# The last two plain blocks of the second network are computed in pairs of seven products too

### What is the reference?

```python
def reference(q, k, v, mem_k, mem_v, w_in, w_out, a, b, w1, w2, w3, w_out2):
    x = attention(q, k, v, mem_k, mem_v)       # local attention in chunks of 32; x is 3072 x 512
    # first network, 512 -> 2048 -> 512
    h = x @ w_in
    g = (a[0] + a[1]*h + a[2]*h**2 + a[3]*h**3) / (1 + |b[0]|*|h| + |b[1]|*h**2 + 1e-6)
    x2 = g @ w_out
    # second network, 512 -> 1024 -> 512
    return ((x2 @ w1) * (x2 @ w2)) @ w3 @ w_out2
```

### What does the change do?

All six blocks go in three pairs; the plain path is removed. The units are now formed in the first network, blocks 1 to 4, in 16 pieces of seven 128-column tiles: POOL makes four sums of 128 columns and the low parts (of 512 and of 384 columns), ACT the high parts. Their POOL instructions wait for `g_ready`. This replaces the two 512-column POOL instructions per piece that split the plain weights. In the first network's last block POOL, ACT and DVE form the combos of the first pair out of x blocks loaded into weight slots that have been used up. The first three products of the first pair stand at the last two `g @ w_out` steps (two before the fifteenth, one before the sixteenth), where 24 matmuls of the first plain step stood before the fifteenth. The next pair's two x blocks are loaded behind the sixth and the seventh ring load of a pair (counted from zero), where the second pair's were loaded as the first pair began.

```diff
-PLAIN = 2
 UNITS = JS
 PRODUCTS = 7
-PAIRED = (NBLK - PLAIN) // 2
+PAIRED = NBLK // 2
 TRIPLES = UNITS * PAIRED
-HALF_W = 2 * P
-UNIT = 2 * PRODUCTS * HALF_W
-MADE_IN = (0, 2, 3, 4, 5, 6, 7, 1)
+UNIT = 4 * PRODUCTS * P
+FIRST_PART = 4
+COMBO_SLOT, RING_SLOTS, LATE_SLOT = 3, (10, 12), 2
+WF_ORDER, WF_SLOTS = (0, 4, 1, 5, 2, 6, 3, 7), (14, 15, 0, 1)
+WF_IN = (3, 1, 2, 1, 1)
+FIRST_HI = {6: 0, 7: 1, 8: 3, 9: 4, 10: 5, 11: 2, 13: 6}
+FIRST_LO = {8: 0, 11: 3}
+LAST_LO = (5, 4, 6, 1)
...
+        def load_unit(i, n):
+
+            w, c = n // 2, n % 2
+            for at, k, j in ((0, 0, i + 4), (7, 2, i + 4), (1, 0, i), (3, 2, i)):
+                sp.dma_start(raw_units[n % 2][:, at, :], w_v[w][j, :, k + c, :]).then_inc(unit_raw_loaded[n % 2], 16)
+
+        sp.wait_ge(sh.raw_split, 2 * SLOTS)
+        load_unit(0, 0)
+        load_unit(0, 1)
...
+        def store_part(i, n, part):
+
+            w, c, p = n // 2, n % 2, 2 * (i * PIECES + n) + part
+            first, last = ((0, FIRST_PART), (FIRST_PART, PRODUCTS))[part]
+            hi_at, lo_at = [((2 * c + a) * PRODUCTS + first) * P for a in range(2)]
+            size = (last - first) * P
+            sp.wait_ge(unit_hi, p + 1)
+            sp.dma_start(units[2 * i + w, :, hi_at:hi_at + size],
+                         f32(unit_his_at[:, 0:last - first, :]).rearrange("p n c -> p (n c)")).then_inc(hi_stored, 16)
+            sp.wait_ge(unit_lo, p + 2)
+            sp.dma_start(units[2 * i + w, :, lo_at:lo_at + size],
+                         f32(unit_los_at[n % 2][:, first:last, :]).rearrange("p n c -> p (n c)")).then_inc(lo_stored, 16)
+
+        def pieces(i, last=False):
             for n in range(PIECES):
-                j = i * (PIECES // 2) + n // 2
-                sp.dma_start(raw[:, :].rearrange("p (k c) -> p k c", k=KC), w_v[n % 2][j, :, :, :])\
-                    .then_inc(raw_loaded, 16)
-                sp.wait_ge(raw_split, i * PIECES + n + 1)
-                sp.dma_start(bweights[j, :, (2 + 2 * (n % 2)) * BLK:(4 + 2 * (n % 2)) * BLK],
-                             f32(split[:, :, :].rearrange("p a b -> p (a b)"))).then_inc(split_stored, 16)
+                store_part(i, n, 0)
+                store_part(i, n, 1)
+                if not (last and n >= 2):
+                    sp.wait_ge(lo_stored, 32 * (i * PIECES + n) + 48)
+                    load_unit(*((i, n + 2) if n < 2 else (i + 1, n - 2)))
...
+        sp.wait_ge(y_stored, 16 * 3)
+        for u in range(2):
+            sp.wait_ge(w_out_done, (NBLK - 1) * (SLOTS - 1) + u + 1)
+            sp.dma_start(x_first[u][:, :, :, :].rearrange("p t k c -> p t (k c)"),
+                         by_tile(x2T)[:, bass.ds(u * (BLK // P), BLK // P), :]).then_inc(pair_loaded, 16)
+        sp.wait_ge(hi_stored, 16 * (2 * SLOTS + 1))
+        sp.wait_ge(lo_stored, 16 * (2 * SLOTS + 1))
...
+        def load_pair(p, n):
+
+            sp.wait_ge(combo_lo, all_combo_los(p - 1))
+            if p == 1:
                 sp.wait_ge(wf_lo_ready, JS)
+                sp.wait_ge(y_stored, 16 * (NBLK + 1))
+            x = (x_one, x_two)[n]
+            sp.dma_start(x[:, :, :, :].rearrange("p t k c -> p t (k c)"),
+                         by_tile(x2T)[:, bass.ds((2 * p + n) * (BLK // P), BLK // P), :]).then_inc(pair_loaded, 16)
+
+        def load_ring(k):
...
+                sp.wait_ge(w_out_done, (NBLK - 1) * (SLOTS - 1) + RING_SLOTS[k] + 2)
             else:
...
+        for i in range(WF_BUFS):
+            load_wf(i)
         load_ring(0)
-        store_out(0)
-        load_pair(1)
-        store_out(1)
+        load_ring(1)
+        store_x2(NBLK - 1)
+        for i in range(WF_BUFS, 2 * WF_BUFS):
+            load_wf(i)
         for k in range(2, TRIPLES):
-            if k % UNITS > 1 or k == 1:
+            p = k // UNITS
+            if k % UNITS > 1:
                 load_ring(k)
+            if k in (2, 3):
+                load_wf(2 * WF_BUFS + k - 2)
+            if k % UNITS >= UNITS - 2 and p + 1 < PAIRED:
+                load_pair(p + 1, k % UNITS - UNITS + 2)
             if k % UNITS == UNITS - 1:
-                p = k // UNITS
                 if p + 1 < PAIRED:
                     load_ring(k + 1)
                     load_ring(k + 2)
...
-        def piece_hi(i, n):
-            p = i * PIECES + n
-            pool.wait_ge(raw_loaded, p * 16 + 16)
-            pool.wait_ge(split_stored, p * 16 + 16)
-            pool.tensor_tensor(out=split[:, 0, :], in0=raw[:, :], in1=ones[:, :].broadcast_to([P, BLK]),
-                               op=ALU.mult).then_inc(raw_hi_ready, 1)
-
-        def piece_lo(i, n):
-            pool.wait_ge(raw_hi_ready, i * PIECES + n + 1)
-            pool.tensor_tensor(out=split[:, 1, :], in0=raw[:, :], in1=f32(split[:, 0, :]),
-                               op=ALU.subtract).then_inc(raw_split, 1)
-
+        def unit_sums(i, n):
+
+            u = raw_units[n % 2]
+            pool.wait_ge(unit_raw_loaded[n % 2], 64 * (2 * i + n // 2) + 64)
+            pool.wait_ge(g_ready, (i + 1) * SLOTS + 4 * n + 2)
+            pool.tensor_tensor(out=u[:, 5, :], in0=u[:, 0, :], in1=u[:, 1, :], op=ALU.subtract).then_inc(t_made, 1)
+            pool.tensor_tensor(out=u[:, 4, :], in0=u[:, 7, :], in1=u[:, 0, :], op=ALU.subtract).then_inc(t_made, 1)
+            pool.wait_ge(t_made, 4 * (i * PIECES + n) + 1)
+            pool.tensor_tensor(out=u[:, 2, :], in0=u[:, 7, :], in1=u[:, 5, :], op=ALU.subtract).then_inc(t_made, 1)
+            pool.wait_ge(t_made, 4 * (i * PIECES + n) + 3)
+            pool.tensor_tensor(out=u[:, 6, :], in0=u[:, 3, :], in1=u[:, 2, :], op=ALU.subtract).then_inc(t_made, 1)
+
+        def unit_los(i, n, part):
+
+            first, last = ((0, FIRST_PART), (FIRST_PART, PRODUCTS))[part]
+            pool.wait_ge(unit_hi, 2 * (i * PIECES + n) + part + 1)
+            pool.wait_ge(g_ready, (i + 1) * SLOTS + 4 * n + 4 + part)
+            pool.tensor_tensor(out=unit_los_at[n % 2][:, first:last, :], in0=raw_units[n % 2][:, 1 + first:1 + last, :],
+                               in1=f32(unit_his_at[:, 0:last - first, :]), op=ALU.subtract).then_inc(unit_lo, 1)
...
+                unit_sums(i, n)
+                if n == PIECES - 1:
+                    x_los(i + 2)
+                unit_los(i, n, 0)
+                unit_los(i, n, 1)
+
+        def first_sum(n, k):
+
+            pool.wait_ge(g_ready, (NBLK - 1) * SLOTS + 5 + 2 * n + k)
+            to, a, b, op = ((s_first[0][:, :, k, :], x_first[1][:, :, k, :], x_first[1][:, :, 2 + k, :], ALU.add),
+                            (x_first[1][:, :, k, :], x_first[0][:, :, k, :], x_first[1][:, :, k, :], ALU.subtract),
+                            (s_first[1][:, :, k, :], s_first[0][:, :, k, :], x_first[0][:, :, k, :], ALU.subtract),
+                            (s_one[:, :, k, :], x_first[0][:, :, 2 + k, :], s_first[1][:, :, k, :], ALU.subtract))[n]
+            made = pool.tensor_tensor(out=to, in0=a, in1=b, op=op)
+            if k == 1:
+                made.then_inc(sums_of_x, 1)
+
+        def first_lo(k):
+
+            pool.wait_ge(combo_hi, combo_his_made(0, 2))
+            pool.wait_ge(g_ready, (NBLK - 1) * SLOTS + 13 + k)
+            pool.tensor_tensor(out=in_tiles(combo(2, 1)[:, k, :]), in0=s_first[1][:, :, k, :],
+                               in1=in_tiles(f32(combo(2, 0)[:, k, :])), op=ALU.subtract).then_inc(combo_lo_pool, 1)
+
+        pool.wait_ge(pair_loaded, 32)
+        pool.wait_ge(hi_stored, 16 * (2 * SLOTS + 1))
+        pool.wait_ge(lo_stored, 16 * (2 * SLOTS + 1))
+        for n in range(4):
+            if n >= 2:
+                pool.wait_ge(sums_of_x, n - 1)
+            for k in range(2):
+                if n == 3 and k == 0:
+                    pool.wait_ge(sums_of_x, 3)
+                first_sum(n, k)
+        for k in range(2):
+            first_lo(k)
...
+        def unit_his(i, n, part):
+
+            p = (i - 1) * PIECES + n
+            first, last = ((0, FIRST_PART), (FIRST_PART, PRODUCTS))[part]
+            act.wait_ge(t_made, 4 * p + 4)
+            act.wait_ge(hi_stored, 16 * (2 * p + part) + 16)
+            act.wait_ge(unit_lo, 2 * p + part + 1)
+            nc.scalar.activation(unit_his_at[:, 0:last - first, :], raw_units[n % 2][:, 1 + first:1 + last, :], ACT.Copy)\
+                .then_inc(unit_hi, 1)
+
         with act.Fori(1, NBLK - 1) as i:
             for m in range(2, SLOTS):
                 step(i, m)
+                if m % 4 >= 2:
+                    unit_his(i, m // 4, m % 4 - 2)
...
+            step(NBLK - 1, m, last=True)
+            if m in FIRST_HI:
+                combo_his(0, FIRST_HI[m])
...
+            if m in FIRST_LO:
+                combo_los(0, FIRST_LO[m])
...
+            if k == 0:
+                dve.wait_ge(g_lo_ready, NBLK * SLOTS)
+            first_los = LAST_LO if k == 0 else ()
+            for n in first_los[0:2]:
+                combo_los(0, n)
...
-                start_ab(0, 0)
+                unit_ready(0)
```

(237 more changed lines are left out.)

178 lines of the change are left out of this document (13 added, 165 removed).

### What does the profiler show before the change?

The page is one execution under the profiler, slowest core; times in us unless marked ns, Lnnn a source line. Parts: engine busy times, 40 slices in busy tenths (PEclk is TensorE's granted clock), DMA queues, the critical chain, the costliest instruction groups (busy, mean ns, idle before and its releaser), DMA issues.

```text
span 1070.1 us, 16242 instructions
## 1 busy us (share of the span) xinstructions
PE 1055.2 (99%) x6196; PEld 872.0 (81%) x6196; DVE 798.8 (75%) x1119; ACT 598.6 (56%) x970; POOL 195.3 (18%) x158
## 2 busy tenths in 40 slices
PE   7999989999999999999999999999999999999998
PEld 6878877888888888888888888888888888888887
DVE  4159988989999999999999998944543665636660
ACT  4357877877767777866877787643523111411111
POOL 3613322211122112022121200115610100200000
PEclk9999998999999999999999999999999999999999
DMA  9969985201211201211121133469740634333412
GB/s 289 262 164 214 247 218 206 59 26 40 78 59 59 78 29 49 88 59 49 39 78 59 59 119 121 145 216 356 274 177 6 250 138 146 143 133 138 145 63 79
DMA packets 135354, 137.94 MB, mean 129 GB/s; under 512 B 90636, under 2 KB 115212, under 8 KB 130060
## 3 DMA queue, kind: packets, MB, share of 16 engines
q1 hardware_dynamic: 133580, 134.18, 39.2%
q10 hardware_dynamic: 1728, 3.15, 0.8%
HBM read 94.31 MB, written 42.99 MB: 128 GB/s over the span
## 4 chain that ended last, share of the span: by engine, by line
PE 65%; DVE 26%; issue 5%; ACT 3%; DMA 1%; ACTq 0%; SPq 0%; DVEq 0%
PE banks L1722 14%; PE banks L1617 8%; PE banks L258 8%; PE banks L1633 8%; DVE nr L1462 5%; DVE nr L1459 5%; PE banks L768 4%; DVE nr L1466 4%; PE banks L1756 4%; PE banks L1739 4%; PE banks L1649 4%; DVE g_lo L1471 4%; DVE sq L1442 3%; DVE poly L1449 3%; PE banks L787 3%
## 5 line engine op out<-in xcount | busy, mean ns | idle before, releaser
L258 PE MATMUL banks<-x_hi,weights 128*128 128x512 f32 x768 | 251.7, 390 | 0.0
L1617 PE MATMUL banks<-g_hi,weights 128*128 128x512 f32 x768 | 251.5, 389 | 0.1
L1617 PEld LDWEIGHTS banks<-g_hi,weights 128*128 128x128 f32 x768 | 144.1, 188 | 31.0 <-DVE g_lo L1471 1.0
L258 PEld LDWEIGHTS banks<-x_hi,weights 128*128 128x128 f32 x768 | 144.2, 188 | 29.9
L1722 PE MATMUL banks<-weights,ring 128*128 128x512 f32 x672 | 154.8, 389 | 0.0
L1617 PE MATMUL banks<-g_lo,weights 128*128 128x512 f32 x384 | 149.5, 389 | 0.0
L258 PE MATMUL banks<-x_lo,weights 128*128 128x512 f32 x384 | 149.4, 389 | 0.0
L1722 PEld LDWEIGHTS banks<-weights,ring 128*128 128x128 f32 x672 | 126.2, 188 | 26.2
L1244 ACT ACTIVATE g_hi<-nr 128x512 fp32r<-128x512 f32 x96 | 60.7, 632 | 86.5 <-DVE nr L1466 86.5
L1236 ACT ACTIVATE rq<-sq,ln_bias 128x512 f32<-128x512 f32 x96 | 69.8, 727 | 27.6 <-DVE sq L1442 27.2
L1462 DVE SCALAR_TENSOR_TENSOR nr<-nr,rq 128x512 f32<-128x512 f32 x96 | 82.0, 854 | 3.3
(11 more groups left out here) (125 smaller groups left out, 1680.1 us busy)
## 6 DMA issues: line engine op xcount, KB each, us to landing
ring<-second_mlp_products_dram SPq DMA_DIRECT2D x15, 1792.0 KB, 7.2
second_mlp_products_dram<-ring SPq DMA_DIRECT2D x16, 896.0 KB, 4.3
second_mlp_weights_dram<-split SPq DMA_DIRECT2D x16, 512.0 KB, 3.0
weights<-second_mlp_weights_dram SPq DMA_DIRECT2D x8, 1024.0 KB, 5.0
x_raw<-x_transposed_dram SPq DMA_DIRECT2D x7, 1024.0 KB, 4.9
v_sb<-in_v SPq DMA_DIRECT2D x44, 160.0 KB
qk_sb<-in_q SPq DMA_DIRECT2D x24, 256.0 KB, 3.7
x_transposed_dram<-y_sb SPq DMA_DIRECT2D x6, 1024.0 KB, 4.5
```

The source lines that it names most:

```text
L258: last = nc.tensor.matmul(to[:, :], slot[:, m, a, cols], x[:, c, :], start=c == 0 and n == 0, stop=c == KC - 1 and n == 2)
L1617: last = nc.tensor.matmul(bank[4 + c][:, :], slot[:, m, a, cols], g[:, m % G_BUFS, :], start=m == 0 and n == 0, stop=m == SLOTS - 1 and n ...
```

### What were the times without the change?

| | before |
|---|---|
| three runs, us | 1071.98, 1073.01, 1074.27 (median 1073.01) |
| profiled execution, its time / its span | 1072.05 / 1070.1 us |
| PE (matmul) busy | 1055.2 us, 99% |
| DVE busy | 798.8 us, 75% |
| ACT busy | 598.6 us, 56% |
| POOL busy | 195.3 us, 18% |
| chain that ended last | PE 65%, DVE 26%, issue 5%, ACT 3%, DMA 1% |
| ring load, 1792 KB | x15, median 7.2 us from issue to landing |
| `x_one` load, 1024 KB | x2, median 5.7 us from issue to landing |

### Did it help?

Change in run time: -1.1%.

The changed kernel takes 1060.9 us (median of four runs, 1059.91 to 1061.38) against 1072.51 us (four runs). The two medians are 11.6 us apart, a quotient of 0.9892. The ratio on record is 0.9886, 95% interval [0.9874, 0.9897], or 11 to 13.5 us; it is not the quotient of these medians, which lies within its interval. The profiled execution took 1060.89 us, with a span of 1059.1 us. Applied to the time that the prediction started from, the ratio on record gives 1073.01 x 0.9886 = 1060.78 us. The predicted range began at 1060.8 us: that value lies just under the edge, the median of 1060.9 just over it, 1.6 us under the predicted time.

The account below looks back on a forecast made before the run. The prediction took PE to bound the kernel wherever the change acts: 1073.0 us less 10.9 for 48 matmuls gives 1062.1, plus 0.4 for new waits makes 1062.5 us. Its range was 1060.8 to 1066.0 us.

Parts of the forecast that it names:

- main term: Matmuls in the block pairs: 48 fewer at 0.227 us each, taking 10.9 us off the path.
- the plain stage's DVE, ACT and DMA work: Work that goes with the plain stage; PE never waited for it, so its removal was said to give nothing.
- the step that failed: First network: PE was taken as busy for all of 550 to 600 us, so only removed matmuls would save time.
- one of the 16 pieces of POOL's work: First network: a piece was expected to cost DVE no more than before, about 1.8 us, despite more POOL work.
- The mechanism: First network: DVE instructions on SBUF stretch from 0.68 to 1.53 and 1.66 us beside POOL; those reading PSUM don't.
- The strongest way to the other side: First network: POOL's 16 pieces stretch DVE by 1 us more each, 16 us, giving 1078 us; slower had chance 0.04.
- The 0.4 us added for new waits: Allowance for waits around the ring load, next x blocks and POOL's sums, raising 1062.1 to 1062.5 us.
- The first load of the ring: It waits for weight slot 11, takes 7.2 us and is needed 8.2 us of matmuls later, so just fits.
- POOL's sums in the seventh unit: Sums of the next pair's x blocks, expected to meet DVE in that unit; covered by the 0.4 us for waits.
- The two x loads of the next pair: The next x blocks were expected to land a unit before their sums are needed.
- the starting time: Time of the kernel before from which the prediction subtracted its saving: 1073.0 us.
- the bare count of matmuls: Whole kernel: 1073.0 - 10.9 = 1062.1 us, before 0.4 us was added for waits.

### Why the time fell by 11.6 us, and where the prediction was off

**The main cause is the matmul count.** Three pairs in seven products need 48 matmuls fewer than two pairs and two plain blocks. PE is busy without a gap throughout the second network before and after (367.00 of 367 us from 700 to 1067 us, 365.00 of 365 us from 691 to 1056 us), at 5.44 us for 24 matmuls. The stretch from the last steps of the first network, near 686 us, to the last matmul fell from 380.81 to 369.95 us, 10.86 us; 48 x 0.2267 is 10.88. With 48 matmuls put back into the first pair and nothing else changed, it was 380.81 us again and the kernel took 1071.53 us instead of 1060.9. The prediction's main term, 48 matmuls at 0.227 us, was right, and so was its sentence that the plain stage's DVE, ACT and DMA work would give nothing.

**The remaining 0.8 us are waits of PE in the first network, and the prediction put them at nothing: this is the step that failed.** It held that PE was busy for all of 550 to 600 us, so that only the count of matmuls could matter. DVE, busy 49 of those 50 us, was in truth slower than PE by a little, drew down PE's lead over three blocks of 512 tokens and then held PE up twice, for 0.47 us until 514.08 and for 0.49 us until 601.58 us, each time for the low part of `g`. The rows on either side of the one it read showed it: PE busy 49.96 us from 500 to 550 us and 49.93 us from 600 to 650 us, with 220 matmuls each instead of 222 or 223. The chain of the kernel before, with DVE at 26% of the span, nearly all of it between 258 and 601 us, was the same sign. With nothing but POOL's waits moved in the old kernel, so that POOL works while DVE reads PSUM, five blocks of the first network took 435.20 instead of 436.02 us, the number of the changed kernel. That is read from the traces; the medians (1072.49 and 1072.78 us) are too coarse for 0.8 us.

**POOL's larger work costs DVE less, not as much.** The prediction said that one of the 16 pieces of POOL's work would cost DVE no more than before, which was about 1.8 us; DVE's busy time in 87 us fell from 84.86 to 79.41 us while POOL's rose from 14.83 to 20.86. The mechanism was right: an instruction of DVE with two inputs in SBUF went from 0.68 to 1.53 us beside POOL in the kernel before, one with an input in a PSUM bank stays at 0.68 and 0.75. But the stretch that the prediction read, 400 to 422 us, could not show the second half, since POOL was idle there while DVE read PSUM. Other rows of the same trace do: POOL's 512-column instruction at 210.94 us (1.30 us) ran beside DVE's at 210.71 and 211.43 us, which took 0.68 and 0.75 us. In the changed kernel the two DVE instructions that had been stretched to means of 0.90 and 0.94 us are back at 0.69, so that a piece costs DVE next to nothing. What the prediction failed to do was to follow this to its result, that PE's last waits would go. The Trainium skill, "SBUF — State Buffer", section "Who interferes with whom", has the rule: a DVE instruction with two SBUF inputs contends with a GpSimd instruction that reads SBUF, and one with at most one SBUF input, outside the two-port modes, doesn't. The traces agree (1.53 and 1.78 us against 0.68; 0.68 and 0.75 us beside POOL where one input is a bank).

**The strongest way to the other side was real, and half as large as said.** The prediction feared that the added POOL work would stretch DVE by 1 us more a piece, 16 us in all. The changed kernel with POOL made to wait for the low part of `g` in place of `g`, so that it meets DVE's instructions on SBUF, took 1069.33 us, 8.4 us more than 1060.9. The stretching was as feared: by the mean lengths of DVE's instructions a piece cost DVE 2.7 us against 1.8 in the kernel before. Its way to PE was another: 7.4 of the 10.2 us that PE waited were for POOL's own low part of the next block's x, which stood in POOL's queue behind the longer pieces, and only 2.8 for DVE. The change keeps its gain because of what two lines of POOL's program wait for.

**The 0.4 us added for new waits were not there.** The first load of the ring, which carries the weights of the pairs, was issued at 683.37 us, and its first weights were taken at 691.12 us with no wait; issue to landing took 7.0 to 7.3 us there, so the margin was about half a microsecond. POOL's sums in the seventh unit (2.40 us each, at 894.05 and 896.53 us) met only DVE additions that read a bank, and these stayed at 0.69 us. The two x loads of the next pair land early enough at their new places: POOL's first two sums of them are done 13 us before ACT begins on that pair. With the loads put behind two ring loads of the next pair, POOL's first sum came 27 us later and the kernel took 1064.38 us, 3.5 us more.

So the forecast of 1062.5 us was 1.6 us above the measured 1060.9: about 0.8 is the missing term, 0.4 the waits that didn't come, and 0.5 the starting time (1.7 together, with 0.1 that no run resolves). Three runs had put the kernel before at 1073.01, the four beside the changed kernel at 1072.51, and the 27 runs beside the experiments at 1072.78; that part of the miss is scatter. The sum that would have held is 1072.8 - 10.9 - 0.8 = 1061.1 us. The range began at 1060.8, 1.3 us under the bare count of matmuls (1062.1): the missing 0.8 and the 0.5 of the starting time used all of it, so that a few hundredths decided on which side of the edge the result fell.

### What carries over to other kernels?

Where the matmul engine shows no gap, price a change by its count of matmuls, and then look at the helper that is itself near 100%: even a PE busy for 49.93 of 50 us may be held up by it, and a range needs room on that side. When POOL must work beside a busy DVE, give each POOL instruction a wait that starts it as DVE enters instructions that read PSUM; here that choice alone was worth 8.4 us with the larger POOL work, and 0.8 us with the smaller. A share of the chain (DVE 26%) says through which engine the chain runs, not what its relief is worth: here 0.8 of 1073 us.

### What did the runs show of the hardware?

- POOL and DVE slow each other by waiting for the other's instruction to end. Beside DVE instructions on SBUF, POOL's subtraction of 512 columns took 1.62 us in the kernel before and 1.72 us in the changed kernel with POOL waiting for the low part of `g`, against 1.30 us beside DVE's PSUM instructions. The DVE instruction that met it ended 0.54 to 0.57 us after it each time (POOL at 576.43 us, DVE at 576.99 us), whether the POOL instruction was long or short. The Trainium skill, "SBUF — State Buffer", section "Summary: rules for kernel authors", says that of such a pair the second to issue is fully blocked until the first finishes. The rows fit this to about 0.1 us: the blocked DVE instruction takes 0.68 us by itself.
- The profiled executions of six kernels with the same attention reached the same place of the first network between 249.65 and 250.86 us. Spans that differ by a microsecond can differ there. Between two marks in the steady part five blocks took 435.20 us, to the hundredth, in the four of them in which POOL's pieces start with `g`, and 436.02 and 443.93 us in the two in which they start with its low part.
